# Block-form gate logits for odd tiles, and transposes in place of pick passes

**Profile.** How to read it: one execution, slowest core, us unless ns; L and a number is a source line. 1 busy time by engine, 2 the same in 40 slices (tenths; PEclk the granted TensorE clock), 3 DMA queues, 4 the chain that set the end, 5 groups by cost and what they waited for, 6 DMA issues and landing times.

```text
span 2075.1 us, 29005 instructions
## 1 busy us (share of the span) xinstructions
PE 2056.7 (99%) x10873; PEld 1848.4 (89%) x10873; DVE 1339.2 (65%) x2478; ACT 754.2 (36%) x1714; POOL 246.6 (12%) x319
## 2 busy tenths in 40 slices
PE   9999999999999999999999999999999999999999
PEld 7889888998988998898898899899888899999998
DVE  6755766666656666666665666665666777676666
ACT  5642235333333333333333333323343444443332
POOL 1740011011000001101000001100112010010000
PEclk9999999999999999999999999999999999999999
DMA  6400111111111111111111111101110344555553
GB/s 209 140 1 21 44 44 44 44 49 46 52 58 58 44 44 44 44 48 44 54 51 64 44 44 44 44 21 36 57 46 26 115 169 175 191 198 196 197 200 112
DMA packets 107288, 164.00 MB, mean 79 GB/s; under 512 B 8624, under 2 KB 67728, under 8 KB 107152
## 3 DMA queue, kind: packets, MB, share of 16 engines
q1 hardware_dynamic: 107152, 162.15, 23.3%
HBM read 135.38 MB, written 26.74 MB: 78 GB/s over the span
## 4 chain that ended last, share of the span: by engine, by line
PE 95%; DVE 3%; ACT 1%; issue 1%; POOL 0%; DMA 0%; SPq 0%; DVEq 0%; ACTq 0%
PE ps L1399 30%; PE ps L1400 30%; PE ps L1398 30%; PE ps L1353 2%; PE ps L1324 1%; PE ps L1340 1%; DVE acc L1085 1%; PE ps L1315 0%; DVE acc L1081 0%; PE ps L1460 0%; PE ps L1363 0%; DVE wa_lo L1023 0%; PE ps L1482 0%; DVE h_lo L1101 0%; DVE x_lo L1012 0%
## 5 line engine op out<-in xcount | busy, mean ns | idle before, releaser
L1398 PE MATMUL ps<-x_hi,wa_hi 128*128 128x384 f32 x1596 | 538.6, 337 | 8.6 <-ACT h_sum L777 5.9
L1399 PE MATMUL ps<-x_lo,wa_hi 128*128 128x384 f32 x1596 | 537.2, 337 | 0.0
L1400 PE MATMUL ps<-x_hi,wa_lo 128*128 128x384 f32 x1596 | 535.8, 336 | 0.0
L1085 DVE SCALAR_TENSOR_TENSOR acc<-ps,plan,acc 128x512 f32<-128x512 f32 x504 | 375.8, 747 | 152.0 <-PE ps L1400 149.9
L1400 PE MATMUL ps<-w_hi,h_lo 128*128 128x512 f32 x1152 | 456.2, 396 | 0.0
L1399 PE MATMUL ps<-w_lo,h_hi 128*128 128x512 f32 x1152 | 454.4, 394 | 0.0
L1398 PE MATMUL ps<-w_hi,h_hi 128*128 128x512 f32 x1152 | 448.7, 390 | 2.3 <-DVE w_lo L1035 1.4
L1398 PEld LDWEIGHTS ps<-x_hi,wa_hi 128*128 128x128 f32 x1596 | 300.3, 188 | 33.2 <-ACT h_sum L777 8.4
L813 ACT ACTIVATE h_hi<-h_sum 128x384 fp32r<-128x384 f32 x288 | 151.3, 525 | 476.4 <-DVE h_sum L1095 476.4
L1399 PEld LDWEIGHTS ps<-x_lo,wa_hi 128*128 128x128 f32 x1596 | 300.3, 188 | 22.2
L1400 PEld LDWEIGHTS ps<-x_hi,wa_lo 128*128 128x128 f32 x1596 | 300.1, 188 | 0.0
(11 more groups left out here) (137 smaller groups left out, 2210.4 us busy)
## 6 DMA issues: line engine op xcount, KB each, us to landing
raw<-stream SPq DMA_DIRECT2D x180, 256.0 KB, 2.9
wb_hi<-kept_hi SPq DMA_DIRECT2D x18, 896.0 KB, 4.4
wb_lo<-kept_lo SPq DMA_DIRECT2D x18, 896.0 KB, 6.4
wa_hi<-kept_hi SPq DMA_DIRECT2D x17, 896.0 KB, 4.6
wa_lo<-kept_lo SPq DMA_DIRECT2D x17, 896.0 KB, 6.8
half_raw<-stream SPq DMA_DIRECT2D x48, 128.0 KB, 2.6
kept_hi<-half_hi SPq DMA_DIRECT2D x24, 256.0 KB, 2.4
kept_lo<-half_lo SPq DMA_DIRECT2D x24, 256.0 KB, 2.8
```

The lines of the kernel that those rows point to most:

```text
L1085: ins = nc.vector.scalar_tensor_tensor(acc[:, tok, :], y, plan[:, tok, e:e + 1], acc[:, tok, :], ALU.mult, ALU.add)
L1398: nc.tensor.matmul(out_ap, a_hi, b_hi, start=first, stop=False, **free)
L1399: nc.tensor.matmul(out_ap, a_hi, b_lo, start=False, stop=False, **free)
L1400: return nc.tensor.matmul(out_ap, a_lo, b_hi, start=False, stop=last, **free)
```

**Timings so far.**

| | before |
|---|---|
| median of the three runs | 2076.51 us |
| span of the profiled execution | 2075.1 us |
| TensorE matmuls busy | 2056.7 us (99%), 10873 instructions |
| TensorE weight loads busy | 1848.4 us (89%) |
| VectorE busy | 1339.2 us (65%) |
| ScalarE busy | 754.2 us (36%) |
| DMA, mean over the span | 79 GB/s |
| TensorE's share of the chain that ended last | 95% |

**Computes.**

```python
x = attention(q, k, v)                    # 2304 x 512
logits = x @ w_gate                       # 512 x 8
P = exp(logits - logits.max())
for _ in range(8):
    P /= P.sum(1, keepdims=True) + 1e-09
    P /= P.sum(0, keepdims=True) + 1e-09
    P *= N / E
out = sum(P[:, e:e+1] * (relu(x @ w1[e]) @ w2[e]) for e in range(8))
xn = out / rms(out) * rms_g
result = (silu(xn @ w_gate2) * (xn @ w_val)) @ w_out
```

**Patch.** For an even tile nothing changes but the place of the weights. For an odd tile the logits were B11 and T1 with the first half of the gate weights and B22 with the second, 12 passes; they become B22 with the sum of both halves and T3 with the negated first half, 8 passes. The gate weights therefore get four more terms, made by VectorE during attention; the terms stand 16 columns apart, and the 128 columns that one pass loads reach over the terms behind it. The pick matrix goes, and so do the 36 pick passes: 18 transposes of 16x128 pieces take their place, nine at k = 4 and nine at k = 5 of step 2, and VectorE adds the two parts in one sum over 128 x 18 x 8 x 2 elements where it copied 128 x 144.

```diff
@@ -203,6 +203,9 @@
 
 X_AT = [0, 1, 0]
 
+GATE_TERMS = 2 * DC
+GATE_COLS = 2 * E * (GATE_TERMS - 1) + P
+
 
 def build(nc, q_loc, k_loc, v_loc, q_str, k_str, v_str, gate_w, stream, rms_g, out):
     fp32, f32r, bf16 = mybir.dt.float32, mybir.dt.float32r, mybir.dt.bfloat16
@@ -289,7 +292,7 @@
     idle = at("idle", [P, 512], bf16, last_x)
 
     cursor[0] = ACC2
-    gate = att("gate", [P, DC, P], f32r, DC * P * 4)
+    gate = att("gate", [P, GATE_COLS], f32r, GATE_COLS * 4)
     logits_t = att("logits_t", [2 * E, NT, T], fp32, NT * T * 4)
     assert cursor[0] <= SMALL, cursor[0] - SMALL
 
@@ -297,9 +300,8 @@
     ident = att("ident", [P, P], fp32, P * 4)
     ones = att("ones", [P, P], fp32, P * 4)
     plan = att("plan", [P, NK, E], fp32, NK * E * 4)
-    gate_raw = att("gate_raw", [P, DC, E], fp32, DC * E * 4)
+    gate_raw = att("gate_raw", [P, GATE_TERMS, E], fp32, GATE_TERMS * E * 4)
     g_col = att("g_col", [P, DC], fp32, DC * 4)
-    pick = att("pick", [2 * E, E], fp32, E * 4)
     neg_max = att("neg_max", [P, 2, 2 * NL], fp32, 4 * NL * 4)
     row_sum = att("row_sum", [P, 2, NL], fp32, 2 * NL * 4)
     row_inv = att("row_inv", [P, 2, NL], fp32, 2 * NL * 4)
@@ -344,7 +346,7 @@
     w2_loaded = [sem("w2_loaded0"), sem("w2_loaded1")]
     small_loaded = sem("small_loaded")
     const_step = sem("const_step")
-    consts = sem("consts")
+    gate_mixed = sem("gate_mixed")
     cleared = sem("cleared")
     idle_ready = sem("idle_ready")
     ident_ready = sem("ident_ready")
@@ -530,7 +532,7 @@
         load_qk(3)
         load_v(2)
         load_v(3)
-        sp.dma_start(gate_raw[:], gate_w).then_inc(small_loaded, 16)
+        sp.dma_start(gate_raw[:, 0:DC, :], gate_w).then_inc(small_loaded, 16)
         sp.dma_start(g_col[:], rms_g).then_inc(small_loaded, 16)
         load_w1(0)
         load_w2(0)
@@ -599,9 +601,6 @@
         v = band[:, 1, 0:QS].rearrange("p (a t) -> p a t", t=CLASS)
         nc.gpsimd.affine_select(out=v, in_=v, compare_op=ALU.is_ge, fill=MASKED, base=CLASS - 1,
                                 pattern=[[CLASS, CLS], [0, CLASS]], channel_multiplier=-1).then_inc(band_ready, 1)
-        step(nc.gpsimd.tensor_copy(pick[:], ident[0:2 * E, 0:E]))
-        nc.gpsimd.affine_select(out=pick[:], in_=pick[:], compare_op=ALU.not_equal, fill=1.0, base=-E,
-                                pattern=[[-1, E]], channel_multiplier=1).then_inc(consts, 1)
 
         def x_sum(n, k):
 
@@ -706,6 +705,10 @@
                 for k in range(*SUMS[p].get(s, (0, 0))):
                     x_sums(TP + p, k)
 
+    def gate_part(k):
+
+        return gate[:, 0:2 * E * GATE_TERMS].rearrange("p (t c) -> p t c", c=2 * E)[:, :, k * E:(k + 1) * E]
+
     @block.scalar
     def _(act):
         def exps(m, h):
@@ -857,10 +860,10 @@
                 x_out(m - 1, 1)
             if m + 1 < MPAIRS:
                 exps(m + 1, 1)
-            if m == 0:
-                act.wait_ge(small_loaded, 32)
+            if m == 1:
+                act.wait_ge(gate_mixed, 2)
                 act.wait_ge(cleared, 3)
-                nc.scalar.activation(gate[:, :, 0:E], gate_raw[:], ACT.Copy).then_inc(gate_ready, 1)
+                nc.scalar.activation(gate_part(0), gate_raw[:], ACT.Copy).then_inc(gate_ready, 1)
             if 1 <= m < 5:
                 for o in (2 * (m - 1), 2 * (m - 1) + 1):
                     if o < NPROD:
@@ -1058,9 +1061,15 @@
                 shift(m + 1, 1)
                 ones_column(m + 1)
             normalise(m)
-            if m == 1:
+            if m == 0:
+                dve.wait_ge(small_loaded, 32)
+                nc.vector.tensor_tensor(gate_raw[:, DC:DC + 2, :], gate_raw[:, 0:2, :], gate_raw[:, 2:4, :],
+                                        ALU.add).then_inc(gate_mixed, 1)
+                nc.vector.tensor_scalar(gate_raw[:, DC + 2:DC + 4, :], gate_raw[:, 0:2, :], -1.0, None,
+                                        ALU.mult).then_inc(gate_mixed, 1)
+            if m == 2:
                 dve.wait_ge(gate_ready, 1)
-                nc.vector.tensor_tensor(gate[:, :, E:2 * E], gate_raw[:], gate[:, :, 0:E].bitcast(fp32),
+                nc.vector.tensor_tensor(gate_part(1), gate_raw[:], gate_part(0).bitcast(fp32),
                                         ALU.subtract).then_inc(gate_ready, 1)
 
         def evac(s, place):
@@ -1148,7 +1157,8 @@
             if s == 3 and k == 0:
                 dve.wait_ge(logits_done, 1)
                 v = plan[:].rearrange("p n e -> p (n e)")
-                link(nc.vector.tensor_copy(v, misc[0][:, 0:NK * E]))
+                parts = misc[0][:, 0:NK * 2 * E].rearrange("p (n b e) -> p n e b", b=2, e=E)
+                link(nc.vector.tensor_reduce(plan[:], parts, axis=AX.X, op=ALU.add))
                 nc.vector.tensor_reduce(top[:, 0:1], v, axis=AX.X, op=ALU.max).then_inc(part_max, 1)
             if s == 3 and k == 3:
                 dve.wait_ge(max_row, 1)
@@ -1391,8 +1401,6 @@
             values(m, 1)
             if m:
                 turn_x_tok(m - 1, 1)
-        pe.wait_ge(consts, 1)
-
         def three(out_ap, a_hi, a_lo, b_hi, b_lo, first, last, read_between=False):
             free = dict(skip_group_check=read_between)
             nc.tensor.matmul(out_ap, a_hi, b_hi, start=first, stop=False, **free)
@@ -1454,21 +1462,22 @@
                 pe.wait_ge(turned_out, x_job(MPAIRS - 1, 1) + 1)
             if t >= 2:
                 pe.wait_ge(logits_t_out, t - 1)
-            terms = [(O_B11, 0), (O_B21, 1)] if t % 2 == 0 else [(O_B11, 0), (O_T1, 0), (O_B22, 1)]
-            ins = [(o, 2 * hf + c, c, x) for o, hf in terms for c in range(2) for x in (x_hi, x_lo)]
-            for k, (o, chunk, c, x) in enumerate(ins):
-                last = nc.tensor.matmul(misc[t % 2][:, 0:T], gate[:, chunk, :], x[:, p, o, c, :], start=k == 0,
-                                        stop=k == len(ins) - 1)
+            terms = [(O_B11, 0), (O_B21, 2)] if t % 2 == 0 else [(O_B22, DC), (O_T3, DC + 2)]
+            ins = [(o, first + c, c, x) for o, first in terms for c in range(2) for x in (x_hi, x_lo)]
+            for k, (o, term, c, x) in enumerate(ins):
+                last = nc.tensor.matmul(misc[t % 2][:, 0:T], gate[:, 2 * E * term:2 * E * term + P], x[:, p, o, c, :],
+                                        start=k == 0, stop=k == len(ins) - 1)
             last.then_inc(logits_t_done, 1)
 
-        def picks():
-            for n in range(NK):
-                if n % SUB == 0:
-                    pe.wait_ge(logits_t_out, NT)
+        def turn_logits(first, end):
+
+            pe.wait_ge(logits_t_out, NT if end == NK else NT - 1)
+            for n in range(first, end):
                 i = n % SUB
-                last = nc.tensor.matmul(misc[0][:, n * E:(n + 1) * E], logits_t[:, n // SUB, i * P:(i + 1) * P],
-                                        pick[:], start=True, stop=True)
-            last.then_inc(logits_done, 1)
+                last = nc.tensor.transpose(misc[0][:, 2 * E * n:2 * E * (n + 1)],
+                                           logits_t[:, n // SUB, i * P:(i + 1) * P], ident[0:2 * E, 0:2 * E])
+            if end == NK:
+                last.then_inc(logits_done, 1)
 
         def turn_x(p, i):
             j, c = 1 - i // DC, i % DC
@@ -1489,8 +1498,8 @@
                     turn_x_tok(MPAIRS - 1, a)
             if s < TP and k in (1, 3):
                 logits(2 * s + k // 2)
-            if s == 2 and k == 5:
-                picks()
+            if s == 2 and k in (4, 5):
+                turn_logits(*((0, NK // 2) if k == 4 else (NK // 2, NK)))
             if s == 3 and k == 2:
                 pe.wait_ge(part_max, 1)
                 nc.tensor.matmul(misc[1][0:1, 0:P], top[:, 0:1], ident[:], start=True, stop=True).then_inc(max_row, 1)
```

**Effect.** The edit hardly moved the run time (-0.27%).

The kernel with the change takes 2071.44 us (median of 11 runs, 2068.09 to 2073.26); the kernel before 2076.41 us (11 runs beside them). The ratio is 0.9973, 95% interval 0.9964 to 0.9982: 5.6 us less by the ratio, 5.0 us by the medians. A second set of seven runs of the same kernel gave 2070.77 us and 0.9969 [0.9955, 0.9983].

The account below looks back on a forecast made before the run. TensorE was taken to bound the kernel where the change acts. Picks 7.4 - 2.3 = 5.1 us plus gate passes 1.4 us give 6.5 us: 2076.5 - 6.5 = 2070.0 us, 8 times in 10 within 2066.5 to 2073.5.

Parts of the forecast that it names:

- this exchange: Picks to transposes in step 2: 7.4 us with the low clock behind, less 2.3 us, so 5.1 us gained.
- the pace of a pick pass: Each of eighteen 16x128 transposes was put at 0.10 us, 1.9 us in all, 2.3 us with two starts.
- That the clock would hold: Two transpose groups of about 1 us bring no fall, since the picks ran over 2 us before the clock fell.
- That a freed gate pass is worth 0.17 us, less the four ahead of a wait: Twelve gate passes go, 12 x 0.17 = 2.1 us; four stand ahead of a wait, so 1.4 us counted.
- one such wait: TensorE's 0.6 us wait for h_lo, within 130 to 150 us, would grow by most of what four passes free.
- That the added VectorE work costs nothing: The larger VectorE sum and two small operations during attention stand beside VectorE's idle time and cost nothing.
- The sum: All terms together save 6.5 us, mostly reaching the end: 2076.5 - 6.5 = 2070.0 us.
- The way it could have turned out slower: Each transpose group draws about 3.3 us at low clock; waits eat the rest and 2 us more: 2078 us; slower 0.04.

**Why the prediction was right, and where its parts were off.**

**The main cause.** The kernel is faster by 5.0 us (medians) to 5.6 us (ratio) of 2076.4 mainly because the 36 pick passes went. They held TensorE, which bounds this stage, for 5.33 us, and the granted clock fell to 0.50 (1.2 for 2.4 GHz) inside them and stayed there for the next twelve passes of 128x384, at 0.32 us each for 0.17. The 18 transposes in their place take 1.3 us and a start of 0.2 us for each of the two groups, and the clock stays at 1.00. From trace to trace this exchange is worth 5.6 us (-4.55 and -1.80 us, +0.77 us for the first group); the forecast had 5.1, because it put a transpose at the pace of a pick pass, 0.10 us (and 18 of them at 1.9 us, where the product is 1.8), and it took 0.07. With the transposes alone, the logits of odd tiles left at 12 passes, the kernel took 2073.54 us (ratio 0.9979 [0.9968, 0.999]): 3.1 us less by the medians and 4.4 us by the ratio, so the timed runs confirm the cause more surely than the last microsecond of its size.

**That the clock would hold.** The forecast was right, but its reason was looser than it looked. It took the picks' own fall, over 2 us after their start, to mean that groups of about 1 us are safe. They were, but 2 us would not have been. With the picks cut into two groups of 18 passes, 2.10 us each, each group still drew 3.4 us at clock 0.50, beginning 0.4 and 0.9 us after the group's end, and the kernel took 2077.44 us, no gain at all. One row of 18 transposes (1.21 us) left the clock alone; each done twice (36, 2.32 us) brought it down. So more narrow work in a row brings it down, whichever of the two instructions it is, and with no pause of TensorE: it was busy for the whole of these windows. The mean granted clocks of the timed runs agree and add a limit; one that rounds to 1.0 leaves no room for a stretch of 3.4 us, and one of 0.998 or less means more than 6.2 us at the lower level. Of the 101 runs with the picks in one row whose clock is recorded none has such a mean of 1.0; of the 63 with single transposes 23 have, five of the eleven of the change among them, and only four are at 0.998. With the transposes doubled four of eleven have it too, so 2.3 us bring a fall often and not always. With the picks in four groups of 1.0 to 1.2 us the clock stayed at 1.00 in the profile, but seven of the twelve runs are at 0.998 or less, and the kernel took 2077.66 us; that such groups are safe is shown for the transposes and not for the picks.

The Trainium skill, "TensorE: Matmul & The Clock Gate", section "HAM oscillation — how this bites in real kernels", looks for the fall in pauses of TensorE; here the measurement decides, since the clock fell with TensorE busy. The same page says in "Part 4: PE-mode transpose" that transposes don't count as busy in the same way; the 36 transposes agree with that, but the picks are plain matmuls and did the same, and 18 transposes did no harm.

**That a freed gate pass is worth 0.17 us, less the four ahead of a wait.** Right in kind, 0.3 us too high. The twelve passes that leave the logits of the odd tiles are 2.1 us; 1.4 were counted and 1.1 came. Four went in each of the expert layer's first three steps, 0 to 2. The four in step 0 kept 0.4 us of 0.65, the four in step 1 nothing of 0.72, because a wait for VectorE's h_lo (the low part of the hidden layer's values) grew by as much, and the four in step 2 all of 0.70. The forecast saw one such wait where there were two: the one of 0.4 us in step 0 was new. With that part alone the kernel took 2076.2 us (0.9989 [0.9977, 1.0001]), 0.4 us less by the medians. That the waits come from VectorE's order is shown by moving h_lo ahead of the logits copies and of two of its other operations: both waits went, and TensorE was 1.8 us earlier behind the transposes and 2.1 us at 232 us. Two profiles then lost 1.5 us, at 234 us or at 1463 us, and the kernel took 2069.04 us for 2069.66.

**That the added VectorE work costs nothing.** Right for its time, wrong for its place in the program. The two small operations take 0.16 us each in idle time, and the sum 0.45 us for a copy of 0.30. But with the two operations on VectorE an 8 KB load of instructions falls into the last stores: one piece of the last store lands about 1.1 us later, and the end comes 5.0 us after the last output pass starts instead of 3.8. All eight profiles with the operations on VectorE show it, and none of the six profiles without them. In the kernel before, the same load starts 1.1 us after the span has ended. With the two operations moved to GpSimd and the transposes in one row, it starts 1.4 us after the end, and the kernel took 2068.75 us for 2069.66. So that their place on VectorE decides when the load falls is shown; which engine the load serves, and how it holds up the store, is not. The Trainium skill, "Runtime: NRT & Kernel Launch", section "Instruction fetch mechanics", says that an engine fetches its instructions in blocks by a DMA queue and that this is mostly hidden. The traces agree as far as they were read: the profile after lists 137 such packets in its span (89 in one queue, 48 in the other), and only the one amid the last stores was seen to cost time.

**The sum.** Forecast 6.5 us: 5.1 for the picks and 1.4 for the logits. The parts measured 5.6 + 1.1 = 6.7 us, of which the end took 1.1 to 1.2: 5.5 us, against 5.6 us by the ratio and 5.0 us by the medians. The forecast time of 2070.0 us and the range of 2066.5 to 2073.5 us hold the measured 2071.44 us; two errors of 0.5 and 0.3 us went against each other, and the 1.1 us at the end were missing. That the sum came this close is in part luck.

**The way it could have turned out slower**, by the forecast, was that each group of transposes brings its own stretch at the low clock, priced at 3.3 us each. It didn't happen, but it is just what two groups of 18 pick passes of 2.1 us do. The price was too high: a stretch of 3.4 us at half the clock costs 1.7 us, so two would have taken 3.4 of the 6.5 us forecast and left a gain of about 3 us.

**What stays open.** 36 of 100 runs of the kernel before took over 2079.6 us, up to 2084.7; of 74 runs of the eight kernels with transposes none did, and none lay over 2.5 us above its own median. This fits the ratio's giving more than the medians. The other kernels with the picks have such runs too: 4 of 12 in two groups, 3 of 12 in four, and 1 of 12 in one row beside the shorter logits. The change delayed by 40 full-width passes, so that all later stages came as late as before, has none (2077.35 us), so the later stages' place in time is not the cause; neither is the low clock alone, which the doubled transposes have too. None above that mark was profiled; the nearest is one with four groups of picks, at 2079.2 us, which lost 4.7 us between 1463 and 1490 us, in waits to which the profile puts no releaser and a stretch at the low clock. How picks at 165 us would lead there is not known.

**What to carry to other kernels.**

Price small passes of TensorE by what follows them as well: read the granted clock and the pace of the full-width passes behind a row of narrow ones, for here 5.3 us of narrow passes cost 7.4. Shorten such a row until the clock holds. Breaking it up is no sure way: the picks in halves of 2.1 us gained nothing, and in quarters of 1.0 to 1.2 us they kept the clock in the profiled execution and yet the kernel took 2077.66 us. One profile shows one execution, so read the mean clock of every timed run beside it. When passes go on the engine that bounds a stage, ask for each one which wait comes next behind it; and look at the last microseconds of the trace when instructions were added to an engine.

**What the runs showed of the hardware.**

- The granted clock fell to 0.50 with TensorE busy all the time, after 2.1 us (18 pick passes) or 2.3 us (36 transposes) of narrow passes in a row, and not after 0.66 or 1.21 us of transposes. After the 2.3 us it fell in the profile but not in at least four of eleven timed runs. The fall came up to 1.3 us after the row's end (inside it for the row of 5.3 us), and a stretch lasted 3.4 us, or 6.8 us behind the row of 5.3 us.
- Long waits of TensorE were followed by such a stretch in some executions only: behind waits of 1.8, 1.9 and 2.5 us (at 232, 1463 and 1468 us of three kernels) 3.4 us at clock 0.50 followed and cost about 1.5 us, behind others of 1.7, 1.7 and 1.8 us none.
- In all eight profiles in which a load of 8 KB of instructions falls amid the last stores, one piece of a store lands about 1.1 us late (3.5 us from issue for 2.3 in the kernel with the change); in the six in which it falls behind them none does.
